# First head loaded in both halves, first iteration reordered, last head's logits from unnormalised sums, gate sums ahead of a turn

**Profile.** How to read it: one execution, slowest core, us unless ns; L and a number is a source line. 1 busy time by engine, 2 the same in 40 slices (tenths; PEclk the granted TensorE clock), 3 DMA queues, 4 the chain that set the end, 5 groups by cost and what they waited for, 6 DMA issues and landing times. The chain is left out here.

```text
span 847.9 us, 12271 instructions
## 1 busy us (share of the span) xinstructions
PE 805.3 (95%) x4223; PEld 657.7 (78%) x4224; DVE 576.7 (68%) x1065; ACT 333.8 (39%) x499; POOL 365.9 (43%) x287
## 2 busy tenths in 40 slices
PE   5999999999999998996999999979999999999995
PEld 5777677777767767885788888877988998998994
DVE  4776767777786626464555556559888788788774
ACT  1133343343333331222333323255555555555552
POOL 1433456555561001956756654556222322322323
PEclk9999999999999999898999999999999999999999
DMA  6322344332321004778767766670000000000100
GB/s 162 95 56 75 89 121 138 95 100 81 102 66 36 19 0 135 234 227 255 230 203 235 219 207 194 205 253 1 1 1 1 38 1 0 38 1 1 38 1 37
DMA packets 51424, 84.61 MB, mean 100 GB/s; under 512 B 17008, under 2 KB 23152, under 8 KB 51376
## 3 DMA queue, kind: packets, MB, share of 16 engines
q1 hardware_dynamic: 33200, 37.26, 15.2%
q10 hardware_dynamic: 15696, 38.61, 14.6%
q0 software_dynamic: 2480, 8.13, 3.0%
HBM read 59.59 MB, written 10.49 MB: 83 GB/s over the span
## 5 line engine op out<-in xcount | busy, mean ns | idle before, releaser
L596 POOL TENSOR_TENSOR w_lo<-stage,w_hi 128x1024 fp32r<-128x1024 f32 (+1 forms) x62 | 140.3, 2296 | 73.3 <-ACT w_hi L753 69.5
L649 POOL TENSOR_TENSOR g_lo<-t_g,g_hi 128x384 fp32r<-128x384 f32 x64 | 65.3, 1021 | 183.5 <-ACT g_hi L798 183.5
L1241 PE MATMUL ps_o<-probs,v 128*65 128x384 f32 x384 | 139.8, 486 | 0.0
L753 ACT CAST w_hi<-stage 128x1024 fp32r<-128x1024 f32 x72 | 74.9, 1048 | 159.1 <-POOL w_lo L596 69.8
L701 ACT ACTIVATE probs<-ps_s 128x768 f32<-128x768 f32 x96 | 77.9, 811 | 129.2 <-PE ps_s L1230 129.1
L908 DVE TENSOR_REDUCE row_max<-ps_w 128x1 f32<-128x768 f32 x92 | 86.6, 954 | 44.6 <-PE ps_w L1288 44.3
L1524 PE MATMUL ps_in<-x_hi,w_hi 128*128 128x384 f32 x256 | 86.5, 338 | 5.7 <-DVE x_lo L1146 3.4
L1524 PE MATMUL ps_in<-x_lo,w_hi 128*128 128x384 f32 x256 | 86.1, 337 | 0.0
L1524 PE MATMUL ps_in<-x_hi,w_lo 128*128 128x384 f32 x256 | 85.9, 336 | 0.0
L1541 PE MATMUL ps_acc<-w_hi,g_hi 128*128 128x512 f32 x192 | 77.4, 403 | 4.5 <-ACT g_hi L798 2.1
L1241 PEld LDWEIGHTS ps_o<-probs,v 128*65 128x65 f32 x384 | 50.2, 137 | 38.7 <-issue 35.8
(11 more groups left out here) (216 smaller groups left out, 1734.5 us busy)
## 6 DMA issues: line engine op xcount, KB each, us to landing
stage<-in_moe_w_dram ACTq DMA_DIRECT2D x56, 512.0 KB, 4.2
zkq<-in_kq_dram SPq DMA_DIRECT2D x16, 384.0 KB, 3.5
q<-k SPq DMA_DIRECT2D x32, 192.0 KB, 3.3
x_in<-xb SPq DMA_DIRECT2D x17, 256.0 KB, 4.4
y_rows<-y_sb SPq DMA_DIRECT2D x16, 256.5 KB, 3.4
stage<-in_moe_w_dram SPq DMA_DIRECT2D x8, 512.0 KB, 4.4
stage<-in_moe_w_in_dram ACTq DMA_DIRECT2D x8, 512.0 KB, 5.1
stage<-in_moe_w_out_dram ACTq DMA_DIRECT2D x8, 512.0 KB, 4.0
```

Source lines behind the costliest of these rows:

```text
L596: ins = nc.gpsimd.tensor_tensor(w_lo[par][:, c, cols], stage[:, c % STAGES, cols], w_hi[par][:, c, cols].bitcast(F32), ALU.subtract)
L649: nc.gpsimd.tensor_tensor(g_lo[s % 2][:], t_g[:], g_hi[s % 2][:].bitcast(F32), ALU.subtract).then_inc(g_ready, 1)
L753: nc.scalar.copy(w_hi[par][:, c, :], stage[:, c % STAGES, :]).then_inc(w_hi_done, 1)
L1241: ins = nc.tensor.matmul(ps_o[0:D + 1, a, 0:HALF], v1[h % 3][:, j, 0:D + 1], probs[j % 2][:, a * HALF:(a + 1) * HALF], start=(j == 0), sto ...
```

**Old kernel.**

| | before |
|---|---|
| time, median of three runs | 849.48 us (846.15 to 849.56) |
| profiled execution, its own time | 849.69 us |
| its span in the profile | 847.9 us |
| TensorE busy (matmuls) | 805.3 us, 95% of the span |
| VectorE, ScalarE, GpSimd busy | 68%, 39%, 43% |
| mean granted TensorE clock | 0.99 of full speed |

**Reference program.**

```
q, k, v: (2, 8, 768, 64)   centroids: (8, 16, 64)   all f32
q_assign = argmax(normalised q . normalised centroids)     # per token, 16 clusters
k_assign = argmax(normalised k . normalised centroids)
scores = q k^T / 8, kept where q_assign == k_assign, else -1e9
attn   = exp(scores - max) / (sum + 1e-9);  o = attn v
x      = o as (1536, 512)                                  # 8 heads side by side
logits = x @ w_gate;  expert = argmax;  gate = softmax(logits)[expert]
x      = gate * (relu(x @ w1[expert]) @ w2[expert])        # 8 experts, 512 -> 1024 -> 512
h      = x @ w_in;  out = (h * tanh(softplus(h))) @ w_out  # 512 -> 2048 -> 512
```

**Patch.** Four things are done.

- Head 0's two halves are loaded a second time, straight into the other partitions, through a slot of the staging buffer. ScalarE rounds them into place (five copies), so that head 0 needs no moves; head 1's rounding is ScalarE's too and its remainders are GpSimd's. VectorE makes the constant tiles before it handles the centroids. GpSimd waits for head 0's cap before it splits head 3.
- Iteration 0 is written out on its own: two row-maxima tiles of head 1 come ahead, most fillers are left out, and ScalarE copies the cap instead of VectorE.
- The last head's share of the logits comes from its unnormalised sums, multiplied by w_gate in a 65x9 tile whose last column gives the denominators; the share of the head next to it is summed by VectorE during the last head. The rows themselves are finished later, partly by ScalarE. The last turn of x and its logits go.
- The gate sums stand ahead of the turn of the first gathered block.

```diff
@@ scalar, start
+            act.dma_start(stage[0:D, STAGES - 1, 0:S], qk[0][D:2 * D, :]).then_inc(zero_loaded, 16)
+            act.dma_start(stage[D:2 * D, STAGES - 1, 0:S], qk[0][0:D, :]).then_inc(zero_loaded, 16)
...
+            act.wait_ge(kq_loaded[0], 16)
+            nc.scalar.copy(k1[0][:], zkq[0][:]).then_inc(zero_hi, 1)
+            act.wait_ge(zero_loaded, 32)
+            nc.scalar.copy(q0[0][0:D, :], stage[0:D, STAGES - 1, 0:S]).then_inc(zero_hi, 1)
+            nc.scalar.copy(k0[0][D:2 * D, :], stage[D:2 * D, STAGES - 1, 0:S]).then_inc(zero_hi, 1)
+            nc.scalar.copy(q1[0][0:D, :], stage[0:D, STAGES - 1, 0:S]).then_inc(zero_hi, 1)
+            act.wait_ge(kq_loaded[1], 16)
+            nc.scalar.copy(k1[1][:], zkq[1][:]).then_inc(hi_first, 1)
@@ gpsimd
             pool.wait_ge(nat_m, 1)
+            pool.wait_ge(hi_first, 1)
+            nc.gpsimd.tensor_tensor(k0[1][0:D, :], zkq[1][0:D, :], k1[1][0:D, :].bitcast(F32), ALU.subtract)
+            nc.gpsimd.tensor_tensor(q0[1][D:2 * D, :], zkq[1][D:2 * D, :], k1[1][D:2 * D, :].bitcast(F32),
+                                    ALU.subtract).then_inc(lo_first, 1)
+            pool.wait_ge(lo_first, 2)
             for m in range(2, NH + 2):
+                if m == 3:
+                    pool.wait_ge(nat_cap, 1)
@@ scalar, iteration 0
+                    act.wait_ge(cap_full, 1)
+                    nc.scalar.copy(q1[0][D:D + C, :].rearrange("p (a c) -> p a c", a=2),
+                                   ps_w[0][0:C, :, 0:HALF]).then_inc(cap_in, 1)
+                    exps(i, range(1))
                     q_mask(i + 1)
-                    exps(i, range(2, T // 2))
+                    exps(i, range(1, T // 2))
@@ tensor, similarities: head 0 waits for ScalarE's copies, not for moves
-                split_taken(pe, m)
-                pe.wait_ge(moved[b], 48 * (m // QB + 1))
+                if m == 0:
+                    pe.wait_ge(zero_hi, 2)
+                    pe.wait_ge(zero_lo, 1)
+                else:
+                    split_taken(pe, m)
+                    pe.wait_ge(moved[b], 48 * (m // QB + (b > 0)))
@@ tensor, iteration 0
+            def first_scores():
+                cap_turn(0)
+                keep_busy(6, ps_w[1][:, 1, :])
+                scores(0, 0)
+                mask_turn(1)
+                scores(0, 1)
+                products(0, 0)
+                pe.wait_ge(qmask_in, 2)
+                pe.wait_ge(kmask_in, 2)
+                maxima(1, 0)
+                maxima(1, 1)
+                scores(0, 2)
...
@@ vector, last head (head_logits and last_fix run in iteration 15)
+            def head_logits():
...
+                for half in range(2):
...
+                    nc.vector.tensor_tensor(
+                        x_w[:], x[:, (B - 1) * T + ts.start:(B - 1) * T + ts.stop, DM - 2 * D:DM - D]
+                        .unsqueeze(2).to_broadcast([P, T // 2, E, D]),
+                        wx[:, 0, :, :].rearrange("p d e -> p e d").unsqueeze(1).to_broadcast([P, T // 2, E, D]),
+                        ALU.mult).then_inc(head_lg, 1)
...
+                    nc.vector.reduce_sum(lg_part[:, ts, :], x_w[:], AX.X).then_inc(head_lg, 1)
...
+            def last_logits():
...
+                nc.vector.tensor_copy(o_sb[:, HALF:S], ps_o[0:D + 1, 1, 0:HALF]).then_inc(half_saved, 1)
...
+                nc.vector.tensor_tensor(den2[:], den[:], part[:, :, E], ALU.add).then_inc(norm_chain, 1)
...
+                nc.vector.tensor_tensor(lg_raw[:], part[:, :, 0:E], lg_fix[:], ALU.add).then_inc(fix_made, 1)
...
+                nc.vector.reciprocal(rden[:], den2[:]).then_inc(norm_chain, 1)
...
+                nc.vector.tensor_tensor(lg_part[:], lg_raw[:], last(rden[:], E), ALU.mult).then_inc(fix_made, 1)
...
+                nc.vector.tensor_tensor(mine, mine, lg_part[:], ALU.add).then_inc(lg_taken, 1)
@@ tensor, last head
+            def last_head():
+                products(NH - 1, T - 1)
+                keep_busy(4, ps_s[:, 1, :])
...
+                for t in range(T):
+                    if t == T // 2:
+                        pe.wait_ge(half_saved, 1)
+                    ins = nc.tensor.matmul(ps_s[:, 0, t * (E + 1):(t + 1) * (E + 1)], o_sb[:, t * P:(t + 1) * P],
+                                           wa[:], start=True, stop=True)
+                ins.then_inc(lg_full, 1)
+                turn_out()
@@ tensor, routing
-            keep_busy(16, ps_s[:, 1, :])
+            keep_busy(18, ps_s[:, 1, :])
+            pe.wait_ge(gate_ready, 1)
+            for tt in range(NTT):
+                ins = nc.tensor.matmul(ps_w[1][:, 1, 0:2 * COLS], at_lane[:, tt, :],
+                                       gate_in[:, tt, :, :].rearrange("p a c -> p (a c)"),
+                                       start=(tt == 0), stop=(tt == NTT - 1))
+            ins.then_inc(gate_full, 1)
+            keep_busy(6, ps_s[:, 1, :])
...
             turn_block(1)
-            pe.wait_ge(gate_ready, 1)
-            for tt in range(NTT):
-                ins = nc.tensor.matmul(ps_w[1][:, 1, 0:2 * COLS], at_lane[:, tt, :],
...
-            ins.then_inc(gate_full, 1)
```

More of the change, by code:

```diff
@@ L105, in build @@
         x = sb("x", [P, NTT, XW])
+        over_t = ExitStack()
+        wx = over_t.enter_context(nc.sbuf_tensor("wx", [P, 2, D, E], F32))
+        x_w = over_t.enter_context(nc.sbuf_tensor("x_w", [P, T // 2, E, D], F32))
+        over_t.close()
         t_u = sb("t_u", [P, NT])
@@ L163, in build @@
         xr = ab("xr", [P, S])
+        wa = ab("wa", [D + 1, E + 1])
+        lg_part = ab("lg_part", [P, T, E])
+        v_logit = ab("v_logit", [P, E])
+        lg_fix = ab("lg_fix", [P, T, E])
+        lg_raw = ab("lg_raw", [P, T, E])
         at.close()
@@ L260, in build @@
         lo_first = sem("lo_first")
+        zero_loaded = sem("zero_loaded")
+        zero_hi = sem("zero_hi")
+        zero_lo = sem("zero_lo")
+        wx_loaded = sem("wx_loaded")
+        wa_loaded = sem("wa_loaded")
+        wa_set = sem("wa_set")
+        head_lg = sem("head_lg")
+        vs_full = sem("vs_full")
+        fix_made = sem("fix_made")
+        half_saved = sem("half_saved")
         hi_done = sem("hi_done")
@@ L349, in group_of @@
         def group_of(i):
-            return i // 2 - 1 if i >= 2 and i % 2 == 0 else None
+            return i // 2 - 1 if 2 <= i < NH and i % 2 == 0 else None
         def max_place(n, j):
@@ L356, in max_place @@
                 return (ps_w[0], ps_s, ps_o)[j % 3]
+            if n == 1:
+                return ps_w[j % 2]
             if group_of(n - 1) is not None:
@@ L371, in first_taken @@
         def first_taken(eng, m):
-            if m < 2:
-                eng.wait_ge(hi_first, m + 1)
+            if m == 1:
+                eng.wait_ge(hi_first, 1)
             else:
@@ L447, in _ @@
             sp.dma_start(wg[:], moe_w_gate.rearrange("(c p) e -> p c e", p=P)).then_inc(wg_loaded, 16)
+            sp.dma_start(wx[:].rearrange("p a d e -> p (a d e)"),
+                         moe_w_gate[DM - 2 * D:DM, :].rearrange("d e -> (d e)").unsqueeze(0).to_broadcast([P, 2 * D * E])
+                         ).then_inc(wx_loaded, 16)
+            sp.wait_ge(wa_set, 2)
+            sp.dma_start(wa[0:D, 0:E], moe_w_gate[DM - D:DM, :]).then_inc(wa_loaded, 16)
             chunk_from = 6
@@ L675, in save_o @@
                     act.wait_ge(out_full, h)
+                if h == NH - 1:
+                    nc.scalar.copy(o_sb[:, 0:HALF], ps_o[0:D + 1, 0, 0:HALF]).then_inc(o_saved, 1)
+                    return
                 nc.scalar.copy(o_sb[:].rearrange("p (a c) -> p a c", a=2),
@@ L718, in _ @@
                     exps(i, range(T // 2, T))
-            x_turned_in(NH // 2 - 1)
+            act.wait_ge(lg_shift, B)
+            nc.scalar.activation(lg_exp[:], lg_exp[:], ACT.Exp).then_inc(lg_exped, 1)
+            act.wait_ge(norm_chain, 4 * NH)
+            act.wait_ge(out_taken, NH)
+            for t in range(T):
+                ins = nc.scalar.mul(x[:, (B - 1) * T + t, DM - D:DM], fix[:, t, :], rden[:, t:t + 1])
+            ins.then_inc(x_ready, 1)
             act.wait_ge(s_done, T * NH)
@@ L826, in _ @@
         def _(dve):
+            nc.vector.memset(wa[:], 0.0).then_inc(wa_set, 1)
+            dve.wait_ge(wa_set, 1)
+            nc.vector.memset(wa[D:D + 1, E:E + 1], 1.0).then_inc(wa_set, 1)
+            dve.wait_ge(consts, 1)
+            for i in range(2):
+                nc.vector.tensor_scalar(natm[i][:], ident[:, 0:3 * C].unsqueeze(1).to_broadcast([P, T, 3 * C]),
+                                        0.0, None, ALU.mult)
+            nc.vector.tensor_copy(ident_r[:], ident[:])
+            nc.vector.tensor_scalar(ident_b[:], ident[:], -BIG, None, ALU.mult).then_inc(cen_ready, 1)
             dve.wait_ge(cen_loaded, 32)
@@ L852, in _ @@
                                     ALU.subtract).then_inc(cen_ready, 1)
[L853 to L863, removed]
+            dve.wait_ge(zero_hi, 1)
```

(130 more changed lines are left out.)

25 lines of the change are left out of this document (4 added, 21 removed).

**Estimate beforehand.** Three serial stretches, each set by one dependent chain and not an engine's load, were taken to bound the time: fill 8 us, last head 4, routing 2, less 1 for unseen waits, so 836.5 us, between 829.5 and 844.0.

**Outcome.** The kernel now needs 0.53% more time.

The changed kernel takes 851.48 us (median of eight runs, 848.89 to 857.63) against 849.11 us for the kernel before (eight runs, 845.42 to 850.12). The ratio is 1.0053, with a 95% interval of 1.0027 to 1.0079: about half a per cent slower. The profiled execution took 850.5 us, its span is 848.7 us and its mean granted clock 0.982 (before 0.990).

A forecast was written before the change was run, and what follows sets the result against it.

The forecast's parts named there:

- The fill: Start of the kernel through iteration 0: first scores 7 us earlier, iteration 0 about 1 us more, 8 us in all.
- the work runs on back to back: Behind each of three serial stretches: work follows without gaps, so a shift of each chain reaches the end nearly whole.
- give 2.5 us more: Caps of heads 0 and 1: holding head 3's split and copying the cap on ScalarE gain 2.5 us.
- a wait for the moves: Head 0's similarities, from 13.38 us: they take about 1.4 us a side because the moves are waited for.
- that has been busy longer: Head 0's similarities: start near 10 us on a TensorE busy for longer, giving 5 us by the row maxima.
- 5 us were forecast for the row maxima: Fill, head 0: loading and rounding both halves on ScalarE brings the row maxima 5 us earlier.
- The clock: Slower case, near 852 us: VectorE's sums overrun the last head, iteration 0's gaps drop the clock; chance of slower 0.03.
- The last head: From the save of its sums to the logits' first maximum: 7.1 us becomes about 3 us, a gain of 4 us.
- should just fit: Iteration 15, the last head: VectorE's added work should just fit into its idle time there.
- The routing: Gate sums ahead of the first gathered block's turn: 1.2 us, plus about 1 us of slow clock, counted as 2 us.

**Why the prediction was wrong.**

The forecast was 836.5 us, 13 us faster; the kernel became 2.4 us slower by its medians. The main cause is that GpSimd's splits of the next heads (of their keys and queries into a rounded part and a remainder) now meet VectorE's short mask and cap steps. With only those two splits held until the steps are done, the same kernel takes 843.69 us, 0.9951 of the time before; as it was changed it takes 851.48 us, 1.0053 of it.

- **The fill, forecast 8 us.** That it would come earlier was right: in the profiled execution the first scores came 5.3 us earlier (2.3 to 6.7 us over all profiled executions), and the cap of head 1 began 6.7 us earlier. The forecast let this reach the end nearly whole, since behind it "the work runs on back to back". The step that failed is that holding the split of head 3 and copying the cap on ScalarE "give 2.5 us more". It did protect head 0's cap, whose last step took 0.57 us instead of 1.83, but the split of head 3, released there, now met head 1's masks. And the forecast did not follow what the reordered iteration does to the split of head 4, which starts with the end of head 0's last scores. It began 0.3 us behind the start of the cap's last step before, and 0.17 us ahead of the cap's first step now, so that the last step took 1.85 us instead of 0.26. With TensorE's fall to half clock, 4.6 of the 6.7 us were gone by the cap of head 2. With the split of head 4 alone held, it took 16.2 us from the cap of head 1 to that of head 2 instead of 20.7, and the kernel took 845.61 us.
- **Two smaller readings of the fill.** That six similarities took 1.4 us in the kernel before was put down to a wait for the moves. The trace has no idle time in front of them; the matmuls themselves were slower (1.44 us for six, 0.81 in the changed kernel). And the similarities were to run on a TensorE "that has been busy longer", but from 12 us on its granted clock was 0.77, 0.50 and 0.88 in three stretches of 2 us, against 1.00 before; it fell between 10 and 24 us in all six profiled executions with the changed start. Head 0's cap began 3.1 us earlier, where 5 us were forecast for the row maxima ahead of it. What the clock took of that was not tried.
- **The clock.** Gaps in iteration 0 and an overrun of VectorE were named as the way to a slower end, near 852 us, with a chance of 0.03. Both came about, the gaps from a cause that was not seen. That the number fits is luck: with both splits held VectorE overran the last head just the same, and the kernel took 843.69 us. With fillers in TensorE's waits the clock stayed at 1.00, and it took 19.2 us from the cap of head 1 to that of head 2. So the clock is worth 1.5 us of the 20.7, or 2.1 us against another execution, which took 21.3. The other 3.0 us, down to 16.2, are the waits for VectorE.
- **The last head, forecast 4 us; 2.1 measured.** From the save of the sums to the first maximum of the logits it is 5.0 us instead of 7.1. The step that failed is that VectorE's added work "should just fit". Its two products of 1,536 elements took 3.08 and 3.02 us, longer than the sums of the same size (1.75 us each), so its half of the last sums was copied at 321.23 us, 2.5 us after ScalarE's half. TensorE waited 1.71 us for it and its clock fell. The 21 fillers behind took 3.95 us, and VectorE waited 1.19 us for the counts of the experts instead of 0.22.
- **The last store, not forecast.** ScalarE's last rows put the store of x at 327.80 us, beside three 512 KB weight loads; it landed 7.7 us after its issue instead of 3.3, and the first gather left 1.0 us later than before. With the loads issued earlier the store landed in 3.0 us and the gather waited for the token numbers only. What that is worth in time is not shown. That kernel took 854.15 us, its fill having lost more in its profiled execution; with the split of head 4 held as well it took 845.07 us against 845.61 without the earlier loads, which is within the spread of the runs.
- **The routing, forecast 2 us; nothing measured.** The step that failed is, again, that the work behind runs on back to back, so that a first block done earlier would end the kernel earlier. The gate sums moved ahead alone left the time at 1.0020 (0.9998 to 1.0043) of that before. From the token numbers to the second half of the first block it took 12.8 us instead of 15.8, but TensorE's wait for the second expert's weights grew from 1.89 to 5.69 us. Those weights' remainders start on GpSimd behind the first gathers. Over the seven profiled executions beside the one of before, the shift of the first gather and that of the end went the same way: +1.0 and +0.8 us with the change, -7.2 and -7.3 us with both splits held, -6.75 and -4.0 us with one split held and the loads early, -3.05 and -0.5 us with the gate sums alone. The last two differ most, by 2.8 and 2.6 us. In both the granted clock falls twice more behind the first expert, near 420 and 570 us, where it stays at 1.00 in the first two and in the kernel before.
- **A loss at head 13, not forecast.** From the cap of head 12 to that of head 13 the changed kernel's profiled execution lost 1.7 us to half clock, after a wait that the kernel before has too. A loss of 1.4 to 1.7 us stands there in four of the six profiled executions with the changed start, and in neither of the two with the start before; the one with both splits held has none. Whether the change brings it, or chance, is not shown.

What stays open: why the four runs with the loads issued earlier all came out slow, what the clock costs ahead of the first scores and at head 13, what holding the split of head 3 is worth by itself, and how much of the 13 us could be had. With both splits held the kernel took 843.69 us, 4.1 us less than the kernel before took in the same comparison.

**What to carry to other kernels.**

When a chain is made shorter, list what the other engines begin at the new times, above all engines whose operations hold each other up, as VectorE's and GpSimd's did here; when a long operation off the critical path slides onto a 0.2 us step of the path, that step can take as long as the operation (here 1.3 to 1.9 us). Hold such work behind the last of the short steps, not behind the first one that it was seen to hit. Before an earlier start is counted as a gain, find the next wait behind it and the chain that ends that wait.

**What the runs showed of the hardware that was not expected.**

The same wait can cost the clock or not. Ahead of head 13 both kernels have the same pattern, TensorE waiting 0.49 and 1.42 us for VectorE beside a GpSimd split; in the kernel before the granted clock stayed at 1.00 and four products took 1.45 us, in the changed kernel it fell to 0.62 over the next 4 us and they took 2.76 us. All eight profiled executions have these two waits at the same length; behind them the clock fell in four and stayed in four.

A VectorE product of 128x1536 f32 values whose second operand was read with its elements 32 bytes apart took 3.05 us, and a sum over as many values lying side by side 1.75 us. The operation differs, and the way its operands are read. The same trace points to the second: VectorE's difference of two 128x1024 tiles, with all values side by side, took 1.22 us. That is 1.2 ns a column, near the 1.1 of the sum and not the 2.0 of the product.
